# Chunked attention: score blocks of 64 keys, masks on the diagonal triangles only, TensorE work by row halves

## The edit

The scores of a chunk become blocks of 64 keys. For two chunks together and each head, PSUM holds 192 columns: the first 128 are the diagonal triangles, which VectorE masks; the other 64 are the block of early keys with late queries, which ScalarE copies whole. Of odd chunks the upper and lower 64 keys change places in the partitions, for scores, v and k by tokens. The transposes of q and k and the products of scores with v run on halves of 64 rows. The sums of k times v now land in `turn_k` in place of `y`, and chunks alternate between the two banks of `y`. v is loaded with three transfers in place of one.

```diff
+        def turn_rows(src, out, start=0, end=NC):
+            for c in range(start, end):
+                for r in range(2):
+                    rows = slice(r * HB, (r + 1) * HB)
+                    mm = nc.tensor.transpose(out[0:ROWS, r, c * HB:(c + 1) * HB], src[rows, c, :], ident[rows, rows])
-        def attention_products(p, chunks):
+        def score_blocks(p, pairs):
+            for g in pairs:
+                base = (g % 2) * 3 * HB
+                even, odd = 2 * g * P, (2 * g + 1) * P
+                for first, low, wide, col in ((even, 0, P, HB), (odd, HB, P, HB), (odd + HB, 0, HB, 0), (even + HB, HB, HB, 0)):
+                    for j in range(2):
+                        rows = slice(j * HB, j * HB + D)
+                        mm = nc.tensor.matmul(ring[low:low + HB, j, base + col:base + col + wide], kp[rows, first:first + HB],
+                                              qp[rows, p, first:first + wide], start=True, stop=True)
-        def within(p, c):
+        def early_keys(p, g):                     # late_keys: the same with 64 columns, low swapped
+            for c, low in ((2 * g, 0), (2 * g + 1, HB)):
+                for j in range(2):
...
+                    mm = nc.tensor.matmul(y[row:row + wide, c % 2, g * P:(g + 1) * P], v_rows(p, j, c, low, wide),
+                                          att[low:low + HB, j, g, HB:3 * HB], start=(g == 0), stop=False)
...
-            attention_products(p, range(4))
+            wait(pe, full_copied, m * 2)
+            score_blocks(p, (0, 1))
             for c in range(NC):
-                mm = nc.tensor.transpose(turn_k[:, c // CPH, (c % CPH) * ROWS:(c % CPH + 1) * ROWS],
-                                         kp[0:ROWS, c * P:(c + 1) * P], ident[0:ROWS, 0:ROWS])
+                for j in range(2):
+                    if c % 2 == 0:
+                        mm = nc.tensor.transpose(turn_k[:, j, c * D:(c + 1) * D], kp[rows, c * P:(c + 1) * P], ident[rows, rows])
+                    else:
+                        for low in (HB, 0):
+                            first = c * P + HB - low
+                            mm = nc.tensor.matmul(turn_k[low:low + HB, j, c * D:(c + 1) * D], kp[rows, first:first + HB],
+                                                  ident[rows, rows], start=True, stop=True)
...
+        def copy_full(first, end):
+            nc.scalar.activation(att[:, :, first:end, P:3 * HB], scores(first, end)[:, :, :, P:3 * HB], ACT.Copy).then_inc(full_copied, 1)
...  # ScalarE's body, after the range check
+            act.wait_ge(att_done, n * 2 - 1)
+            wait(act, y_done, m)
+            copy_full(0, 2)
             act.wait_ge(kt_turned, n)
...  # after the logarithm
+            act.wait_ge(att_done, n * 2)
+            copy_full(2, CPH)
...  # VectorE's body
             dve.wait_ge(att_done, n * 2 - 1)
-            mask(0, 4)
+            dve.wait_ge(full_copied, n * 2 - 1)
+            mask(0, 2)
...
             dve.wait_ge(att_done, n * 2)
-            mask(4, NC)
+            dve.wait_ge(full_copied, n * 2)
+            mask(2, CPH)
...
         def mask(first, end):
             nc.vector.tensor_tensor(
-                att[:, :, first:end, :],
-                ring[:, :, 0:(end - first) * P].rearrange("p j (c t) -> p j c t", t=P),
+                att[:, :, first:end, 0:P], scores(first, end)[:, :, :, 0:P],
                 causal[:].unsqueeze(1).unsqueeze(1).to_broadcast([P, 2, end - first, P]), ALU.mult).then_inc(att_ready, 1)
```

More of the change, by code:

```diff
@@ L145, in attention_by_chunks @@
         bstep = sb("bstep", [P, 2, D, NC])
-        ktok = sb("ktok", [P, NC, ROWS])
+        ktok = sb("ktok", [P, 2, NC, D])
         st = sb("st", [P, D, NC])
@@ L187, in attention_by_chunks @@
         att_ready = sem("att_ready")
+        full_copied = sem("full_copied")
+        early_done = sem("early_done")
+        late_done = sem("late_done")
         m_done = sem("m_done")
@@ L224, in y_row, with ktok_cols, v_rows, turned @@
             return (j ^ z) * HB
+        def ktok_cols(j, c, wide):
+            return ktok[:].rearrange("p j c d -> p (j c d)")[:, (j * NC + c) * D:(j * NC + c) * D + wide]
         def v_cols(o, j, c, wide):
             return vin[:, o].rearrange("p j c d -> p (j c d)")[:, (j * NC + c) * D:(j * NC + c) * D + wide]
+        def v_rows(o, j, c, low, wide):
+            return vin[low:low + HB, o].rearrange("p j c d -> p (j c d)")[:, (j * NC + c) * D:(j * NC + c) * D + wide]
         def halves(t):
             return t.rearrange("p (z t) -> p z t", z=2)
+        def turned(t):
+            return t[0:ROWS, :, 0:HS].rearrange("p r (c t) -> p c r t", t=HB)
+        def scores(first, end):
+            return ring[:, :, 0:(end - first) * 3 * HB].rearrange("p j (g t) -> p j g t", t=3 * HB)
+        def by_chunk(t):
+            return t.rearrange("p (c r t) -> p c r t", r=2, t=HB)
     def first_alpha(queue, j):
@@ L250, in load_v @@
         def load_v(n, o):
+            pairs_in = vin[:, o].rearrange("p j (g e) d -> p e (j g) d", e=2)
+            pairs_of = v.rearrange("b h (g e r p) d -> e r p (b h g) d", e=2, r=2, p=HB)
             nc.sync.dma_start(
-                vin[:, o].rearrange("p j c d -> p (j c) d"),
-                v.rearrange("b h (c p) d -> p (b h c) d", p=P)[:, bass.ds(n * (2 * NC), 2 * NC), :],
+                pairs_in[:, 0],
+                v.rearrange("b h (g e p) d -> e p (b h g) d", e=2, p=P)[0][:, bass.ds(n * NC, NC), :],
             ).then_inc(v_loaded[o], 16)
+            for r in range(2):
+                nc.sync.dma_start(
+                    pairs_in[r * HB:(r + 1) * HB, 1],
+                    pairs_of[1][1 - r][:, bass.ds(n * NC, NC), :],
+                ).then_inc(v_loaded[o], 16)
         def store(m):
@@ L323, in gpsimd @@
         pool.wait_ge(setup, 10)
-        nc.gpsimd.dma_start(att[0:g_rows, 0, 0, :], over.g_ln.rearrange("(c p) -> c p", p=P)).then_inc(g_loaded, 16)
+        nc.gpsimd.dma_start(att[0:g_rows, 0, 0, 0:P], over.g_ln.rearrange("(c p) -> c p", p=P)).then_inc(g_loaded, 16)
         nc.gpsimd.affine_select(out=causal[:], in_=causal[:], compare_op=ALU.is_ge, fill=0.0, base=0,
                                 pattern=[[1, P]], channel_multiplier=-1).then_inc(setup, 1)
+        pool.wait_ge(setup, 11)
+        nc.gpsimd.tensor_copy(causal[0:HB, HB:P], causal[0:HB, 0:HB]).then_inc(setup, 1)
+        nc.gpsimd.tensor_copy(causal[HB:P, 0:HB], causal[HB:P, HB:P]).then_inc(setup, 1)
         load_q(2)
-        pool.wait_ge(v_loaded[0], 16)
+        pool.wait_ge(v_loaded[0], 48)
         prepare_weights(pool, rec_done, NPAIR, load_q)
@@ L338, in turn @@
                     mm.then_inc(done, 1)
-        def attention_products(p, chunks):
-            for c in chunks:
-                for j in range(2):
[L344 to L347, removed]
-        def within(p, c):
[L351 to L355, removed]
+        def turn_rows(src, out, start=0, end=NC):
+            for c in range(start, end):
+                for r in range(2):
+                    rows = slice(r * HB, (r + 1) * HB)
+                    mm = nc.tensor.transpose(out[0:ROWS, r, c * HB:(c + 1) * HB], src[rows, c, :], ident[rows, rows])
+            return mm
@@ new lines, in score_blocks @@
+        def score_blocks(p, pairs):
[7 more added lines that the diff above has]
+                                              qp[rows, p, first:first + wide], start=True, stop=True)
+            mm.then_inc(att_done, 1)
@@ new lines, in early_keys, with late_keys @@
+        def early_keys(p, g):
+            for c, low in ((2 * g, 0), (2 * g + 1, HB)):
+                for j in range(2):
+                    row = y_row(j, c % 2)
+                    wide = HB if j == 0 else D
+                    mm = nc.tensor.matmul(y[row:row + wide, c % 2, g * P:(g + 1) * P], v_rows(p, j, c, low, wide),
+                                          att[low:low + HB, j, g, HB:3 * HB], start=(g == 0), stop=False)
+            return mm
+        def late_keys(p, g):
+            for c, low in ((2 * g + 1, 0), (2 * g, HB)):
+                for j in range(2):
+                    row = y_row(j, c % 2)
+                    wide = HB if j == 0 else D
+                    mm = nc.tensor.matmul(y[row:row + wide, c % 2, g * P + HB:(g + 1) * P], v_rows(p, j, c, low, wide),
+                                          att[low:low + HB, j, g, 0:HB], start=False, stop=False)
+            return mm
@@ L360, in before @@
                 rows = slice(j * HB, j * HB + D)
-                row = y_row(j, c // CPH)
-                mm = nc.tensor.matmul(y[row:row + D, c // CPH, (c % CPH) * P:(c % CPH + 1) * P], st[rows, :, c - 1],
-                                      qp[rows, p, c * P:(c + 1) * P], start=False, stop=(c in (CPH - 1, CPH)))
+                row = y_row(j, c % 2)
+                mm = nc.tensor.matmul(y[row:row + D, c % 2, c // 2 * P:(c // 2 + 1) * P], st[rows, :, c - 1],
```

(97 more changed lines are left out.)

## The program it belongs to

```python
def _attn_ref(q, k, v, alpha):              # each (4, 8, 768, 48), float32
    state = np.zeros((B, H, D, D)); y = np.zeros_like(q)
    for t in range(S):
        state = alpha[:, :, t, :, None] * state + np.einsum('bhd,bhe->bhde', k[:, :, t], v[:, :, t])
        y[:, :, t] = np.einsum('bhd,bhde->bhe', q[:, :, t], state)
    return y
# x = y as (3072, 384); h = x @ w_in (2048 wide), a rational function of h, @ w_out
# then h = x @ w_in2 (1024 wide), softmax(h) * h, layer norm with g_ln, @ w_out2
```

## Baseline

| what | value |
|---|---|
| median of 3 runs | 793.45 us (792.71 to 798.74) |
| the profiled execution | 793.19 us, span 791.2 us |
| granted TensorE clock | 1.00 |
| busy over the span: PE, DVE, ACT, POOL | 98%, 87%, 71%, 38% |
| chain that ended last, by engine | PE 66%, DVE 21%, ACT 6% |
| masks in that chain (L666) | 2% of the span |
| running products in that chain (L553) | 3% of the span |

### Its profile

One profiled execution on the slowest core, in us unless ns is written; L12 is line 12 of the kernel. 1 busy time (PEld: TensorE's weight loads), 2 busy tenths in 40 slices (PEclk: granted clock), 3 DMA queues, 4 the chain that ended last, 5 costly groups with the idle time before them and its releaser, 6 DMA issues.

```text
span 791.2 us, 16107 instructions
## 1 busy us (share of the span) xinstructions
PE 772.5 (98%) x5403; PEld 721.5 (91%) x5403; DVE 688.1 (87%) x1252; ACT 562.3 (71%) x1139; POOL 303.9 (38%) x406
## 2 busy tenths in 40 slices
PE   8999999898999999999999999999999999999998
PEld 7788787897889999999999999999999999999988
DVE  7999999899998898889888988898889888988853
ACT  4555646788887787778777877787778777877643
POOL 5999998122232323232323232323232323232311
PEclk9999999999999999999999999999999999999999
DMA  9999998200000000000001000100000000000000
GB/s 217 228 248 254 245 265 220 62 1 4 27 1 11 31 11 10 11 31 10 10 10 30 10 10 10 30 10 10 10 30 10 10 10 0 11 11 12 1 20 31
DMA packets 93558, 42.96 MB, mean 54 GB/s; under 512 B 80648, under 2 KB 90448, under 8 KB 93520
## 3 DMA queue, kind: packets, MB, share of 16 engines
q1 hardware_dynamic: 88128, 28.77, 15.2%
q0 software_dynamic: 4592, 13.58, 5.8%
q10 hardware_dynamic: 800, 0.15, 0.1%
HBM read 33.04 MB, written 9.44 MB: 54 GB/s over the span
## 4 chain that ended last, share of the span: by engine, by line
PE 66%; DVE 21%; ACT 6%; issue 4%; DMA 2%; DVEq 0%; POOL 0%; SPq 0%; ACTq 0%; POOLq 0%
PE h_ps L1196 17%; PE acc_ps L1223 16%; PE y_ps L1179 12%; PE z_ps L1241 11%; DVE chunks_bp L553 3%; DVE work L1517 2%; DVE rec L1509 2%; DVE den L1505 2%; DVE chunks_att L666 2%; PE z_ps L1251 2%; PE chunks_y L427 2%; DVE den L1415 1%; ACT rec L1272 1%; ACT g_hi L1346 1%; PE chunks_ring L345 1%
## 5 line engine op out<-in xcount | busy, mean ns | idle before, releaser
L1402 POOL TENSOR_TENSOR g_lo<-work,g_hi 128x384 fp32r<-128x384 f32 x128 | 130.7, 1021 | 397.6 <-ACT g_hi L1346 397.6
L1196 PE MATMUL h_ps<-x,w 128*128 (+1 forms) x1134 | 223.1, 341 | 3.6 <-DVE work L1420 2.4
L1223 PE MATMUL acc_ps<-g_hi,w 128*128 128x384 f32 x768 | 218.3, 338 | 0.0
L1196 PEld LDWEIGHTS h_ps<-x,w 128*128 128x128 f32 x1134 | 198.9, 188 | 9.9 <-DVE work L1420 6.6
L1223 PEld LDWEIGHTS acc_ps<-g_hi,w 128*128 128x128 f32 x768 | 141.2, 188 | 0.2 <-POOL g_lo L1402 0.2
L1223 PE MATMUL acc_ps<-g_lo,w 128*128 128x384 f32 x384 | 129.6, 338 | 0.0
L1325 ACT ACTIVATE h<-h_ps 128x384 f32<-128x384 f32 x126 | 60.7, 482 | 95.3 <-PE h_ps L1196 95.3
L1415 DVE SCALAR_TENSOR_TENSOR den<-h,ncoef,den 128x384 f32<-128x384 f32 x128 | 78.8, 615 | 39.0 <-ACT den L1327 37.6
L1241 PE MATMUL z_ps<-w,x 128*128 128x512 f32 x396 | 99.9, 397 | 2.8 <-DVE lnT L1527 2.8
L1179 PE MATMUL y_ps<-w,lnT 128*128 128x384 f32 x528 | 99.9, 338 | 0.0
L1346 ACT ACTIVATE g_hi<-work 128x384 fp32r<-128x384 f32 x128 | 68.1, 532 | 41.1 <-DVE work L1517 38.0
(11 more groups left out here) (168 smaller groups left out, 1091.8 us busy)
## 6 DMA issues: line engine op xcount, KB each, us to landing
chunks_kin<-in_k_dram SPq DMA_DIRECT2D x32, 144.0 KB, 4.1
chunks_vin<-in_v_dram SPq DMA_DIRECT2D x16, 288.0 KB, 4.7
wstage<-in_moe_w_in_dram POOLq DMA_DIRECT2D x9, 512.0 KB, 5.2
attention_out<-solu SPq DMA_DIRECT2D x64, 72.0 KB, 2.8
out_dram<-ysb SPq DMA_DIRECT2D x24, 192.0 KB, 1.8
work<-in_alpha_dram SPq DMA_DIRECT2D x30, 144.0 KB, 4.2
chunks_qin<-in_q_dram POOLq DMA_DIRECT2D x28, 144.0 KB, 4.9
x<-attention_out SPq DMA_DIRECT2D x7, 576.0 KB, 3.9
```

Of the source, the lines that this page charges most:

```text
L1196: mm = nc.tensor.matmul(h_ps[:, s % 2, 0:TT], w1[:, wz, kc, s * P:(s + 1) * P], xs[:, xz, kc, :], start=(n == 0), stop=(n == 3 * KC - 1))
L1223: mm = nc.tensor.matmul(acc_ps[:, dc, 0:TT], w2[:, wz, f, dc * P:(dc + 1) * P], rhs, start=(f == 0 and n == 0), stop=(f == FC1 - 1 and n = ...
L1402: nc.gpsimd.tensor_tensor(g_lo[:, 1 - o, :], gate[:, 1 - o, :], g_hi[:, 1 - o, :].bitcast(F32), ALU.subtract).then_inc(glo_done, 1)
```

## On the chip

Change in run time: +1.4%.

| kernel | median | ratio to the kernel before, 95% interval |
|---|---|---|
| before | 794.37 us (792.71 to 798.74) | |
| with the change | 805.72 us (802.17 to 806.94) | 1.0137 [1.0106, 1.0168] |

The change costs about 11 us. The profiled execution took 805.28 us, with a span of 803.5 us. All of the loss lies in the attention: the last products with the states start at 146.05 us before and at 158.57 after, 12.5 us later, and the spans differ by 12.3.

The account below looks back on a forecast made before the run. VectorE and TensorE were taken to bound the 16 attention iterations at once. VectorE's net gain of 5 us and TensorE's added 6 us nearly cancel, so no change was forecast, 795 us, range 780 to 812 us.

Parts of the forecast that it names:

- the sum: Attention iterations: VectorE gains 5 us in all, TensorE's growth shows as 6 us; nearly cancelling, no change, 795 us.
- the two ways to its ends: 812 us if row halves' weight loads do not overlap; 781 us if they overlap fully and ScalarE is in time.
- the added loads: Loading v with three transfers instead of one: the prediction gives no term or cost for it.
- VectorE's saving: Masks in each attention iteration: 1.89 us becomes 1.12, 0.77 us saved.
- 0.3 us an iteration: VectorE's net gain per attention iteration after the mask's wait for ScalarE, 5 us in all.
- The wait for ScalarE: First mask waits for ScalarE's copy behind output copy and range sum: 0.4 to 0.5 us given back an iteration.
- TensorE's sum: TensorE's work per attention iteration: 0 to 1.2 us above the present; about 0.4 shows on average, 6 us in all.
- the price of a small instruction: TensorE's small instructions at 37 to 45 ns: products with 48 instructions each take 1.8 to 2.1 us, no less than before.
- The forecast way to 812 us: Weight loads of row halves do not overlap; TensorE alone sets an iteration near 9.5 us. Slower by over 1%: 0.32.

## Afterwards

### Why the range held the time and the sum did not

The forecast was no change, 795 us, within 780 to 812; measured were 805.7 us against 794.4, slower by 1.4%. That the time lies within the range is luck: neither of the two ways to its ends came about, and what moved the time was in none of the terms. The step that failed is that the added loads were put at nothing, without a reason.

**The main cause was not in the sum at all.** To swap the halves of odd chunks, the change loads v with three transfers in place of one, and this split is the largest cost that the runs single out. The kernel before with nothing but that split took 806.8 us against 794.0, ratio 1.0159 [1.0137, 1.0181], which is as much as the whole change costs (1.0137). Taken out of the changed kernel, the split gave back 5.3 of the 11.3 us, to 800.4 us; the other 6 us are open (below). In the kernel before with the split, matmuls waited 5.0 us for k and 2.9 us for v in 127 us of attention, where those of the kernel before had no such wait, although the bytes are the same. The diff showed three transfers, and the profile showed DMA engines at a share of 0.99 to 1.04 from 21 to 100 us; a load that grows in number there had to be priced. The Trainium skill says under "Rules for kernel authors" of "DMA: Bandwidth & Descriptors" that two transfers to disjoint partition halves serialize and that one 128-partition transfer is to be used. The runs agree with the advice: the split, two of whose three transfers go to halves, cost 12.8 us; the reason that the page gives is not something that these runs single out.

**A late transfer was followed by a low clock.** In the profiled run of the changed kernel TensorE waited 2.10 us for a k load, then ran at a granted clock of 0.50, that is 1.2 in place of 2.4 GHz, for some 13 us; two iterations took 11.7 and 11.5 us in place of 8.3. Summed over 120 us as 1 minus the granted clock, that run lost 8.5 us, and the kernel before lost none. The prediction had no term for it. The kernel before with the split lost 3.4 us in that way, after waits of 1.39 and 1.69 us for k.

**VectorE's saving was sized right and is worth nothing by itself.** The two masks of an iteration took 0.69 and 0.42 us, as forecast (0.69 and 0.43), where they took 1.20 and 0.69: 0.77 us saved. But halving the masks in the kernel before, with all else as it was, gave a ratio of 0.9999 [0.9977, 1.0020]: TensorE's chain, 8.2 us an iteration there without a gap, stands right behind VectorE's 8.3. The prediction said that a saving pays only as far as the other engine can follow, and then credited 0.3 us an iteration all the same.

**The wait for ScalarE was about right.** The first mask now waits for ScalarE's copy of whole blocks, which stands behind the output copy and the range sum; forecast were 0.4 to 0.5 us given back per iteration. In an undisturbed iteration the first mask waited 0.40 us and the second, which the forecast left out, 0.18. Over 15 iterations VectorE waited 8.7 us in 21 waits for these copies, 0.58 an iteration.

**TensorE's sum had the wrong sign.** Forecast were 0 to 1.2 us more per iteration. Measured by the starts of its groups in undisturbed iterations, it became 0.4 us less, 7.7 where it was 8.1. The mis-sized term is the price of a small instruction, put at 37 to 45 ns: the 48 of the scores took 1.3 us, 28 ns each, where the 24 before took 1.7. Each set of transposes of q or k fell from 0.8 us to 0.5 or 0.6, while k by tokens rose from 0.8 to 1.4. Weight loads of the halves overlap: for q, 60 loads of 130 ns each kept the loading path busy for 2.1 us. The Trainium skill has it under "Key Properties" of "TensorEngine Tiling (Array Packing)", that different tiles can load weights and multiply in parallel; the trace agrees, with 0.55 us for 12 transposes of 64 rows where 6 of 128 rows take 0.87. But k by tokens, now longer, still stands ahead of the turn of q in TensorE's order, and VectorE waited 5.5 us for q in 9 waits over 15 iterations. So undisturbed iterations are 8.1 to 8.2 us, a gain of 0.1 to 0.2, by estimate about 2 us in all, which the slow iterations swallow. The forecast way to 812 us, weight loads of row halves that do not overlap, did not come.

**What stays open.** With v in one transfer the changed kernel still takes 800.4 us, 1.0084 [1.0059, 1.0108]. Its profiled run, the fastest of four (797.45 us, granted clock 0.996), loses its time in a few slow iterations (8.8, 10.0 and 9.7 us) and not in the steady ones; the other three, at 800.4 to 802.4 us, had clocks of 0.987 to 0.989, and the kernel before 0.998 to 1.000. By estimate from these means, 9 to 10 us of clock were lost in each of the three, against at most 2 in the kernel before. That would be enough for the remaining 6 us, but what brings the clock down more often in this kernel is not shown. Neither more work in TensorE's regular holes (807.5 us, with v in three) nor taking ScalarE's copy out from behind the store (803.4 us with v in one transfer) brought it back. Nor is it settled whether the split costs by its issues or by what is then in flight: issuing two of the three from ScalarE gave 801.9 us, cutting all three to a sixth of their bytes 800.3, both close to the 800.4 of one transfer. The kernel before with the split and one of these remedies, or with v in two transfers of 128 partitions each, was not run.

### What to carry to other kernels

Where the DMA engines' share is near 1, price every transfer that a new layout adds, even when the bytes stay the same, and test that part alone on the old kernel first. Before an engine is relieved, look how far the next one is behind it: here two engines were within 0.2 us of each other and half of the masks was worth nothing. When work moves to an engine, see what stands ahead of it in that engine's order; here a store's landing came to hold a mask.

### What the runs showed that was not expected

A wait of TensorE of 1 to 2 us can be followed by a long stretch at half the clock. In the kernels with TensorE's old work (v in three transfers, half the masks with and without v's bytes) the four stretches lasted less than 4 us each; with row halves they lasted from 3 to 17 us (36 to 49 us in the changed kernel, 78 to 95 us where ScalarE copies the whole blocks ahead of the output), although TensorE was busy 4.00 of 4.00 us in most of these windows. Whether the new TensorE work keeps the clock down, or chance in so few stretches, was not tested apart; five transposes of the whole array an iteration, put into TensorE's regular holes, did not prevent it in the profiled runs.
